# A fused kernel (windowed attention, mixture layer, cosine layer): scores three units ahead, activations of the first turn rounded a step later, queries and keys loaded sooner, Pool's subtractions in parts

**Trace summary.** How to read it: one execution, slowest core, us unless ns; L and a number is a source line. 1 busy time by engine, 2 the same in 40 slices (tenths; PEclk the granted TensorE clock), 3 DMA queues, 4 the chain that set the end, 5 groups by cost and what they waited for, 6 DMA issues and landing times.

```text
span 674.1 us, 10821 instructions
## 1 busy us (share of the span) xinstructions
PE 643.7 (95%) x3960; PEld 611.9 (91%) x3960; DVE 322.7 (48%) x722; ACT 236.3 (35%) x507; POOL 155.2 (23%) x96
## 2 busy tenths in 40 slices
PE   5986699999999999999999999999999999899998
PEld 4875599999999999999999999999899999799996
DVE  5852444232423232423232423234866588866564
ACT  5753431123211123211123211126464466554442
POOL 5653110015300025300025203056500025300000
PEclk9997899999999999999999999999999999999999
DMA  8638500003300013300014300014200012001011
GB/s 276 214 113 282 182 1 2 0 11 135 106 1 0 0 31 126 93 0 0 0 31 124 95 1 0 0 38 122 90 2 1 0 32 93 1 2 47 0 48 47
DMA packets 21828, 39.59 MB, mean 59 GB/s; under 512 B 2080, under 2 KB 13472, under 8 KB 21792
## 3 DMA queue, kind: packets, MB, share of 16 engines
q1 hardware_dynamic: 21708, 39.08, 18.0%
q10 hardware_dynamic: 84, 0.02, 0.0%
HBM read 36.72 MB, written 2.38 MB: 58 GB/s over the span
## 4 chain that ended last, share of the span: by engine, by line
PE 89%; DVE 4%; ACT 2%; DMA 2%; issue 2%; SPq 1%; POOL 0%; DVEq 0%; ACTq 0%
PE bank L794 42%; PE bank L822 29%; PE bank L825 14%; PE bank L786 1%; PE bank L770 1%; PE bank L754 1%; DMA arena<-in_q 1%; DMA arena<-in_k 1%; ACT arena L427 1%; DVE arena L579 0%; DVE arena L642 0%; DVE arena L647 0%; DVE arena L636 0%; DVE hp_lo L609 0%; ACT w_hi L453 0%
## 5 line engine op out<-in xcount | busy, mean ns | idle before, releaser
L794 PE MATMUL bank<-x_hi,w_hi 128*128 128x384 f32 (+1 forms) x576 | 195.7, 340 | 0.0
L794 PE MATMUL bank<-x_hi,w_lo 128*128 128x384 f32 (+1 forms) x576 | 193.5, 336 | 0.0
L794 PE MATMUL bank<-x_lo,w_hi 128*128 128x384 f32 (+1 forms) x576 | 193.2, 335 | 0.0
L343 POOL TENSOR_TENSOR w_lo<-w_raw,w_hi 128x1024 fp32r<-128x1024 f32 (+1 forms) x51 | 115.0, 2262 | 331.2 <-ACT w_hi L458 314.9
L463 ACT ACTIVATE hp_hi<-h_raw 128x384 fp32r<-128x384 f32 x144 | 75.3, 524 | 304.1 <-DVE h_raw L615 284.8
L615 DVE SCALAR_TENSOR_TENSOR h_raw<-bank,p_bc 128x384 f32<-128x384 f32 x96 | 53.4, 557 | 178.3 <-PE bank L794 177.3
L822 PE MATMUL bank<-hp_hi,w_hi 128*128 128x384 f32 x384 | 130.5, 340 | 0.0
L822 PE MATMUL bank<-hp_lo,w_hi 128*128 128x384 f32 x384 | 128.9, 336 | 0.0
L822 PE MATMUL bank<-hp_hi,w_lo 128*128 128x384 f32 x384 | 128.8, 336 | 0.0
L609 DVE TENSOR_TENSOR hp_lo<-h_raw,hp_hi 128x384 fp32r<-128x384 f32 x144 | 90.4, 628 | 70.5 <-ACT hp_hi L463 70.3
L794 PEld LDWEIGHTS bank<-x_hi,w_hi 128*128 128x128 f32 x576 | 108.6, 188 | 4.0 <-issue 1.1
(11 more groups left out here) (51 smaller groups left out, 476.9 us busy)
## 6 DMA issues: line engine op xcount, KB each, us to landing
w_raw<-in_weights SPq DMA_DIRECT2D x43, 512.0 KB, 3.5
arena<-in_q SPq DMA_DIRECT2D x12, 192.0 KB, 5.6
result<-arena SPq DMA_DIRECT2D x9, 256.0 KB, 2.1
w_raw<-in_weights SPq DMA_DIRECT2D x8, 256.0 KB, 5.9
arena<-in_k SPq DMA_DIRECT2D x8, 224.0 KB, 5.3
p_bc<-p_scratch SPq DMA_DIRECT2D x3, 576.0 KB, 8.4
arena<-in_v SPq DMA_DIRECT2D x4, 384.0 KB, 6.1
arena<-in_v SPq DMA_DIRECT2D x4, 320.0 KB, 6.1
```

Of the source, the lines that this page charges most:

```text
L343: return nc.gpsimd.tensor_tensor(w_lo[:, f, cols], raw, w_hi[:, f, cols], ALU.subtract)
L794: last = nc.tensor.matmul(ps[:, 0:TOK], w[:, f, chunk(c)], x[:, c, token_cols(t)], start=c == 0 and i == 0, stop=c == DC - 1 and i == 2)
```

**Starting point.**

- time, median of 3: 675.82 us (675.32 to 676.59)
- profiled execution, own time: 675.87 us
- its span: 674.1 us
- granted TensorE clock, mean of the span: 0.989
- PE busy: 643.7 us (95%)
- DVE busy: 322.7 us (48%)
- ACT busy: 236.3 us (35%)
- Pool busy: 155.2 us (23%)
- DMA, mean: 59 GB/s

**Task.**

```python
# q, k, v: (2, 8, 576, 64)
scores = q @ k.T / sqrt(64); keep 0 <= i - j < 64
attn = exp(scores - max) / (sum + 1e-9)
x = (attn @ v).reshape(1152, 512)
# domain_probs (1152, 4), w1 (4, 512, 1024), w2 (4, 1024, 512)
p = domain_probs / (domain_probs.sum(-1) + 1e-9)
out = sum over e of p[:, e] * (relu(x @ w1[e]) @ w2[e])
# w_in (512, 2048), w_out (2048, 512)
h = out @ w_in
result = (h * cos(h)) @ w_out
```

**Modification.**

- Scores of a unit are made three units ahead of their use and not two, behind the unit's outputs and not ahead of them. In the first units two borrowed banks hold scores (unit 1) and one holds second halves of transposed probabilities (units 0 and 1).
- SP issues loads of queries and keys earlier than loads of values and weights; those of unit 6 no longer stand behind the third load of later weights (`load_later`).
- In the first turn the two roundings of a hidden activation (`hidden_high`, `hidden_low`) come one step later than the product they round.
- DVE, not ACT, rounds two of the first half chunks of weights.
- Pool's subtractions of weights are made in parts of 256 columns in block 0 and of 128 in the two cosine blocks; in blocks 1 to 3 they stay whole. `next_input`, also on Pool, goes cell by cell.

```diff
+SCORED = 3
...
-        s_ps, pt_ps = bank[1:3], bank[3]
+        pt_ps = bank[3]
+
+        def s_banks(m):
+
+            return y_ps[0:2] if m == 1 else bank[1:3]
+
+        def pt_bank(m, h):
+            return y_ps[3] if h == 1 and m < 2 else pt_ps
+
...
             sp.sem_inc(w_in_done[STAGE - 1], 16)
             load_qk(0)
             load_qk(1)
+            load_qk(2)
             load_v(0)
-            load_half(0, 0, half_in)
-            load_half(1, 0, half_in)
-            load_qk(2)
-            load_half(2, 0, half_in)
-            load_half(3, 0, half_in)
+            for f in range(FIRST):
+                load_half(f, 0, half_in)
+            load_qk(3)
             load_v(1)
-            load_qk(3)
-            load_v(2)
             sp.wait_ge(dp_done, 4)
             sp.dma_start(p_scratch.rearrange("e (p j) -> p e j", j=JP),
                          dp_out[0:N // JP, :, :]).then_inc(dp_stored, 16)
             load_qk(4)
+            load_v(2)
             load_half(0, 1, second_in)
+            load_qk(5)
             load_v(3)
             sp.dma_start(w_ahead, weights[0, FIRST]).then_inc(ahead_in, 16)
             sp.wait_ge(dp_stored, 16)
             sp.dma_start(p_bc[:, 0, 0:TOK], p_scratch[0:1, 0:TOK].to_broadcast([P, TOK])).then_inc(p_first_tile_in, 16)
-            load_qk(5)
             load_half(1, 1, second_in)
+            load_qk(6)
+            load_half(2, 1, second_in)
             load_v(4)
-            load_half(2, 1, second_in)
             load_later(5)
             load_half(3, 1, second_in)
-            load_qk(6)
+            load_qk(7)
             load_v(5)
+            load_qk(8)
             load_later(6)
             load_v(6)
-            load_qk(7)
             load_later(7)
+            load_qk(9)
+            load_v(7)
+            load_qk(10)
             sp.dma_start(p_bc[:, 0, TOK:N], p_scratch[0:1, TOK:N].to_broadcast([P, N - TOK])).then_inc(p_first_in, 16)
-            load_v(7)
+            load_v(8)
+            load_qk(11)
             for e in range(1, E):
-                load_qk(7 + e)
+                load_v(8 + e)
                 sp.dma_start(p_bc[:, e, :], p_scratch[e:e + 1, :].to_broadcast([P, N])).then_inc(p_in, 16)
-                load_v(7 + e)
-            load_qk(11)
-            load_v(11)
...
-            def low_part(f, raw, cols):
-                return nc.gpsimd.tensor_tensor(w_lo[:, f, cols], raw, w_hi[:, f, cols], ALU.subtract)
+            def low_part(f, raw, begin, end, part):
+
+                for at in range(begin, end, part):
+                    last = nc.gpsimd.tensor_tensor(w_lo[:, f, at:at + part], raw[:, at - begin:at - begin + part],
+                                                   w_hi[:, f, at:at + part], ALU.subtract)
+                return last
...
-                low_part(f, raw, slice(0, 2 * DM)).then_inc(w_lo_done, 1)
-
-            def low_weights(f, n):
+                low_part(f, raw, 0, 2 * DM, PART).then_inc(w_lo_done, 1)
+
+            def low_weights(f, n, part):
                 pool.wait_ge(w_hi_done, n - FIRST + 1)
-                low_part(f, w_raw[:, f % STAGE, :], slice(0, 2 * DM)).then_inc(w_lo_done, 1)
+                low_part(f, w_raw[:, f % STAGE, :], 0, 2 * DM, part).then_inc(w_lo_done, 1)
...
                 pool.wait_ge(y_taken, y_count((E - 1) * NTOK + t, DC - 1))
-                whole = acc[:, ds1(t), :].rearrange("p a (c n) -> p (a c) n", c=DC)
-                cell = (slice(None), slice(None), token_cols(t))
-                nc.gpsimd.tensor_copy(x_hi[cell], whole).then_inc(x2_hi_done, 1)
-                pool.wait_ge(x2_hi_done, t + 1)
-                nc.gpsimd.tensor_tensor(x_lo[cell], whole, x_hi[cell], ALU.subtract).then_inc(x2_lo_done, 1)
+                for c in range(DC):
+                    cell = acc[:, t, c * TOK:(c + 1) * TOK]
+                    at = slice(t * TOK, (t + 1) * TOK)
+                    nc.gpsimd.tensor_copy(x_hi[:, c, at], cell).then_inc(x2_hi_done, 1)
+                    pool.wait_ge(x2_hi_done, t * DC + c + 1)
+                    last = nc.gpsimd.tensor_tensor(x_lo[:, c, at], cell, x_hi[:, c, at], ALU.subtract)
+                last.then_inc(x2_lo_done, 1)
 
             with pool.Fori(1, E) as e:
                 for f in range(FC):
-                    low_weights(f, e * FC + f)
+                    low_weights(f, e * FC + f, 2 * DM)
             for t in range(NTOK - 1):
                 next_input(t)
             for f in range(FC):
-                low_weights(f, E * FC + f)
+                low_weights(f, E * FC + f, COS_PART)
             next_input(NTOK - 1)
             for f in range(FC):
-                low_weights(f, (E + 1) * FC + f)
+                low_weights(f, (E + 1) * FC + f, COS_PART)
 
 
...
+                if f < FIRST - 1:
+                    high_ahead(FIRST + 1 + f, w_raw[:, f, :], w_in_done[f])
                 if f == 0:
                     hidden_high(0, 0)
+                    copy_second(m)
                     hidden_high(1, 1)
                     hidden_high(2, 2)
                     hidden_high(3, 3)
-                if f < FIRST - 1:
-                    high_ahead(FIRST + 1 + f, w_raw[:, f, :], w_in_done[f])
-                    if f > 0:
-                        high_second(f + 1)
-                if m + 2 < UNITS:
                     exponentials(m + 2, 0)
-                copy_second(m)
-                if f != FIRST:
-                    s = f + FIRST if f < FIRST else f + LAG
-                    hidden_high(s % FC, s)
+                else:
+                    if f <= FIRST:
+                        hidden_high(f + FIRST - 1, f + FIRST - 1)
+                    elif f > FIRST + 1:
+                        hidden_high((f - 1 + LAG) % FC, f - 1 + LAG)
+                    if m + 2 < UNITS:
+                        exponentials(m + 2, 0)
+                    copy_second(m)
                 if m + 2 < UNITS:
                     exponentials(m + 2, 1)
                 x_high(m)
+                if f + 2 < FIRST:
+                    high_second(f + 2)
...
+            masked_maxima(1, 0)
             invert_sums(0, 0)
-            masked_maxima(1, 0)
+            masked_maxima(1, 1)
             invert_sums(0, 1)
-            masked_maxima(1, 1)
+            masked_maxima(2, 0)
             for m in range(AHEAD):
                 copy_first(m)
+                if m == 0:
+                    masked_maxima(2, 1)
+                copy_second_early(m)
                 invert_sums(m + 1, 0)
-                masked_maxima(m + 2, 0)
-                copy_second_early(m)
+                if m == 0:
+                    high_half(2)
+                    high_half(3)
                 invert_sums(m + 1, 1)
-                masked_maxima(m + 2, 1)
                 x_low(m)
+                masked_maxima(m + SCORED, 0)
+                masked_maxima(m + SCORED, 1)
 
             for f in range(FC):
                 m = AHEAD + f
                 if f == 0:
-                    masked_maxima(m + 2, 0)
                     copy_first(m)
+                    invert_sums(m + 1, 0)
+                    invert_sums(m + 1, 1)
                     dve.wait_ge(p_first_tile_in, 16)
...
                     hidden_low(2, 2)
                     hidden_low(3, 3)
-                    masked_maxima(m + 2, 1)
                 else:
+                    if f <= FIRST:
+                        hidden_low(f + FIRST - 1, f + FIRST - 1)
+                    elif f > FIRST + 1:
+                        hidden_low((f - 1 + LAG) % FC, f - 1 + LAG)
+                    copy_first(m)
                     if m + 1 < UNITS:
                         invert_sums(m + 1, 0)
                         invert_sums(m + 1, 1)
-                    if m + 2 < UNITS:
-                        masked_maxima(m + 2, 0)
-                        masked_maxima(m + 2, 1)
-                    copy_first(m)
                 if f == FIRST:
                     dve.wait_ge(p_first_in, 16)
                 else:
                     s = f + FIRST if f < FIRST else f + LAG
                     dve.wait_ge(hp_lo_done, s - HP + 1)
                     weigh(s % FC, s, 0, s // FC, h_ps[0])
-                    hidden_low(s % FC, s)
                 x_low(m)
+                if m + SCORED < UNITS:
+                    masked_maxima(m + SCORED, 0)
+                    masked_maxima(m + SCORED, 1)
+            hidden_low((FC - 1 + LAG) % FC, FC - 1 + LAG)
...
+                if m == 2:
+                    pe.wait_ge(maxed, 2)
+                elif m > 2:
                     pe.wait_ge(maxed, 2 * m)
                 for pair in range(CT):
...
             for m in range(AHEAD):
                 transpose_probs(m, 0)
-                scores(m + 2)
-                if m > 0:
+                if m > 1:
                     pe.wait_ge(x_lo_done, m)
                     up_ahead(m - 1, (0,))
                 transpose_probs(m, 1)
-                if m > 0:
```

(72 more changed lines are left out.)

12 lines of the change are left out of this document (7 added, 5 removed).

**After the run.** The kernel now needs 3.1% less time.

| | time, us | |
|---|---|---|
| kernel before | 675.57 (674.36 to 676.59) | median of 4 runs |
| changed kernel | 654.43 (653.97 to 655.91) | median of 4 runs |
| ratio | 0.9692 (0.9669 to 0.9714) | 95% interval |

The change takes 21.1 us off; 10.5 were forecast, with a range down to 658. The direction was right and the size was half of the truth. The profiled execution has a span of 652.5 us, where that of before had 674.1.

The account below looks back on a forecast made before the run. PE was taken to bound the kernel, with idle time at the links of attention's chain. Gains of 5 + 3 + 2 + 2 = 12 us, less 1.5 for moved waits, gave 665.3 us, range 658 to 672.

Parts of the forecast that it names:

- A late load of queries behind a load that waits for Pool: Attention: PE waits 6.1 us for unit 6's queries; issuing their load earlier gives 5 to 6 us back, 5 in the sum.
- Waits for DVE in attention: Attention: PE waits 3.7 us for DVE's subtraction of x, 3.3 for its copy of probabilities; new orders give back 3.
- both ends of the links stay: Attention's engine chain: the forecast's reason for counting only 3 us of the 7 us of PE's waits for DVE.
- The clock: 40 to 60 and 80 to 90 us: lowered clock loses about 5 us; a fuller PE gets 2 back.
- Pool's whole subtractions hold DVE up in the cosine layer: Late in the kernel: subtractions in parts of 128 columns let DVE in between them, for 2 us.
- 1.5 us for waits that only move elsewhere: Whole sum: 1.5 us taken off the 12 us of gains because some waits would only change place.
- The other side, weights and values late and Pool late with its scalings: Later loads and Pool's delayed scalings of probabilities make PE wait more than it gains: 678 us; chance of slower 0.06.

**Why the prediction had the sign right and half of the size.**

The forecast was 665.3 us, the kernel took 654.4. The largest part of the gain is the new order of work on the engines in attention. Put into the kernel before, the pieces add up: the order of loads alone gave 5.1 us, Pool's subtractions in parts in the two cosine blocks alone 6.6, all loads and all of Pool's parts together 11.4, and the orders of work on PE, ACT, DVE and Pool in attention the last 9.5. Taken back out of the changed kernel, the order of loads costs 8.1 us, the parts in the cosine blocks 4.8 and those in block 0 2.0 to 2.6, so the worth of a piece depends on the others. The costs are small: Pool is busy for 30 us more (155.2 to 185.2), and PE has one new wait of 1.8 us, for the low part of the first hidden activation.

1. *A late load of queries behind a load that waits for Pool, 5 us.* The size was right: with the new order of loads alone the kernel took 670.9 us, 5.1 less. The unit was not. Attention runs in 12 units, each with its own load of queries; the forecast named unit 6, and with unit 6's load moved alone the kernel took 675.4 us, no change. With unit 8's moved alone it took 669.8. SP issued that load at 49.2 us, behind a wait of 10.1 us, a broadcast and two loads of values. That the right size came out is in part luck, since it was given to the wrong load: a wait in the trace was matched with the first load that fitted the story, not with the one issued last before the wait ended. The forecast also read a DMA share of 0.58 from 40 to 60 us as DMA engines with room. They stood nearly idle up to 50 us, while SP waited, and were full from 50 to 60, while PE waited.

2. *Waits for DVE in attention, 3 us of 7.* This is the main step that failed. With loads and Pool's parts of the change but the old orders, the kernel took 663.9 us, and the changed kernel 654.4: the orders give 9.5, of which 7.1 are idle time of PE. The forecast took two waits as they stood in the kernel before, 3.7 us for DVE's x and 3.3 us for its copy, and counted less than half of them, since "both ends of the links stay". The 7 us were too little to start from: with the late load out of the way the two waits were 4.5 and 4.2 us, and four more for DVE, ACT and Pool came to 4.8, so 13.5 us in all, and 5.7 are left in the changed kernel. The ends of the links stay, but what stood between them went. In ACT's queue a rounding that has to wait for PE's down product stood ahead of exponentials that were ready; with that rounding back in its old step the changed kernel took 659.5 us. In DVE's queue maxima stood ahead of a copy. The later rounding alone gave 2.3 us (661.6 for 663.9) and the other orders alone 4.4, but together 9.5, because when one link is loosened PE waits for the other: the wait for the copy rose from 4.2 to 6.7 us when that for x went.

3. *The clock, 2 us of 5.* The forecast's own estimate of the loss was about 5 us. In the profiles PE's busy time fell by 5.0 us for the same matmuls, and the granted clock from 55 to 95 us went from 0.83 to 1.00. Some of it comes with the loads: with unit 8's load alone moved PE was busy for 1.6 us less, and with loads and Pool's parts for 2.9 less. With the order of loads alone it was not less (643.7 us), but there the clock fell a second time, to 0.83 from 570 to 580 us in the cosine layer. The 2.1 us that came last are inside the 9.5 us of the orders. Part of the size stays open, since the changed kernel itself had 0.90 in its first 35 us and a busy time of 640.0 us in one profile (span 655.1 us), and 1.00 and 638.7 us in another (652.5).

4. *Pool's whole subtractions hold DVE up in the cosine layer, 2 us.* The mechanism was right and the size too small. With whole subtractions back in the cosine blocks the changed kernel took 659.2 us, 4.8 more, and two waits of PE came back, of 2.8 and 1.6 us. The forecast had seen only the first and then counted less than all of it. With these parts alone in the kernel before, PE's idle time in the cosine layer fell by 4.4 us; the time fell by 6.6, and the rest is not shown to be theirs. That block 0 has the same hold was left out; whole subtractions there cost 2.0 to 2.6 us in the changed kernel.

5. *1.5 us for waits that only move elsewhere.* With the order of loads alone this came true: 6.1 us of waiting for queries went, and the waits for DVE grew by 2.2 us. In the whole change the other orders took these waits away again, so nothing had to be taken off the sum. Together with the halving in point 2 and the small counts in points 3 and 4 this put the forecast too high, and the time fell 3.6 us below the range.

6. *The other side, weights and values late and Pool late with its scalings, 678 us.* It did not come about: after the change PE waits 0.8 us for Pool, and for no weights or values.

The edits that gave nothing measurable were the cosine layer's input cell by cell (654.6 us without it) and two half chunks rounded on DVE (654.6 us without it). Not settled: why the old order of loads costs 8.1 us in the changed kernel when unit 8's load put late there costs nothing (654.2 us). With the old order PE waits for the queries of units 2, 6 and 8, 8.3 us in all; these loads were not tried one by one. Nor is it settled how the 4.4 us of the other orders divide among scores three ahead, the borrowed banks and the places of maxima and copies.

**What to carry to other kernels.**

When an engine follows a fixed order, ask of each instruction that waits what stands behind it and was ready. A rounding ahead of exponentials, maxima ahead of a copy and a load of weights ahead of queries each cost 1 to 5 us of the kernel's time here, and all were cured by order alone. Such links form one chain, so edits that each give 2 and 4 us can give 9 together; halving each wait "because the others remain" forecasts too little, and waits read before another wait is removed can be too small to start from. Name the load or operation behind a wait by its time of issue in the timeline before you count on moving it, and read the DMA share in stretches no longer than the wait.

**What the runs showed of the hardware.**

A Pool subtraction of 128x1024 float32, of 2.4 to 2.8 us, stretches a DVE operation of 128x384 with two inputs in SBUF from 0.56 us to as much as 2.76, and one of 128x1536, of 3.5 us, to 3.17. A DVE operation of the same shape with one input in PSUM is never over 0.556 us in four profiles: of the kernel before, of the changed kernel, and of the changed kernel with whole subtractions and with parts of 256 columns in the cosine blocks. Eight parts of 128 columns take Pool 3.89 us and not 2.36, and beside them one DVE operation takes 0.67 us at most and another (`hp_lo`, which also has two inputs in SBUF) 0.85. Taking more of Pool's time to give DVE its own was a gain of 4.8 us. With parts of 128 columns in the first block too, where Pool was already busy for 16.6 to 17.9 us of a stretch of 20, the time rose to 656.8 us with a spread of 6.9 us.
